# Windowed attention and two MLP stages: softmax denominators inverted at 128x4 and spread afterwards, other shares of the copies, other places for weight loads and first mixes

### What does this kernel compute?

```python
def _attn_ref(q, k, v, n_global, n_local):
    scores = np.matmul(q, k.transpose(0, 1, 3, 2)) / np.sqrt(D)
    rel = pos[:, None] - pos[None, :]
    is_global = pos[None, :] < int(n_global)
    is_local = (rel >= 0) & (rel < int(n_local))
    keep = is_global | is_local
    dist = np.where(is_global & ~is_local, float(n_local), np.abs(rel))
    scores = np.where(keep, scores - slopes[:, None, None] * dist, -1e9)
    a = np.exp(scores - np.max(scores, axis=-1, keepdims=True))
    a = a / (np.sum(a, axis=-1, keepdims=True) + 1e-09)
    return np.matmul(a, v)

def _moe_ref(x, mu_k, mu_r, w_k, w_v, w_r):      # w_k 512x1024, w_v 1024x512, w_r 512x512
    xk = mu_k * x + (1.0 - mu_k) * x_prev        # x_prev: x one position earlier
    xr = mu_r * x + (1.0 - mu_r) * x_prev
    k = np.maximum(xk @ w_k, 0.0)
    return 1.0 / (1.0 + np.exp(-(xr @ w_r))) * (k * k @ w_v)

def _moe2_ref(x, g_ln, w_ch1, w_ch2):            # w_ch1 512x2048, w_ch2 2048x512
    xn = (x - mu) / np.sqrt(var + 1e-06) * g_ln
    return x + np.maximum(xn @ w_ch1, 0.0) @ w_ch2
```

### What does the change do?

The sums plus 1e-9 stay 128x4 on GpSimd (`den`), and VectorE inverts them at that size. GpSimd then spreads the inverses to 128x256 (`recip`), a cell later than before in its own order; TensorE transposes them into PSUM, and ScalarE copies them to `scale_x`, ahead of the exponentials of each step. Of the two `pT` copies of a cell ScalarE takes the first and VectorE the second; before, ScalarE took both in even cells and one in odd cells. The q and k tiles of a cell come by one transfer. The loads of the first three weight units are issued behind cells 8, 11 and 14 and no longer all behind cell 16; ScalarE rounds them in steps 14, 17 and 20 (before: 18, 20, 22). The first four mixes stand in steps 12, 15, 18 and 21 (before: 17, 18, 19, 20). On the host the q and k arrays are laid out as one.

```diff
@@ -66,13 +66,12 @@
-        q_cell = [ab(f"q_cell{i}", [P, HB]) for i in range(4)]
-        k_cell = [ab(f"k_cell{i}", [P, KW]) for i in range(4)]
+        qk_cell = [ab(f"qk_cell{i}", [P, HB + KW]) for i in range(4)]
         v_cell = [ab(f"v_cell{i}", [P, 3, 2, D]) for i in range(4)]
         ntop, total = ab("ntop", [P, 2, 4]), ab("total", [P, 2, 4])
-        den, scale_x = [ab(f"den{i}", [P, 4, D]) for i in range(2)], ab("scale_x", [P, HB])
+        den, recip, scale_x = ab("den", [P, 2, 4]), [ab(f"recip{i}", [P, 4, D]) for i in range(2)], ab("scale_x", [P, HB])
         rel = ab("rel", [P, W])
@@ -147,7 +146,7 @@
         STEPS = CELLS + 3
-        MIX_AT = (17, 18, 19, 20)
+        MIX_AT, WEIGHTS_AFTER, WEIGHTS_AT = (12, 15, 18, 21), (8, 11, 14), (14, 17, 20)
@@ -162,14 +161,8 @@
-        def den_view(c):
+        def spread_view(c):
             return bank[:, O_BANK[c % 2], HB:2 * HB]
-
-        def on_dve(c, j):
-            return j == 1 and c % 2 == 1
-
-        PT_ACT = [sum(not on_dve(m, j) for m in range(c + 1) for j in range(2)) for c in range(CELLS)]
-        PT_DVE = [sum(on_dve(m, j) for m in range(c + 1) for j in range(2)) for c in range(CELLS)]
@@ -368,8 +364,7 @@
                     sp.wait_ge(s_full[u], 2 * (c - 3))
-            sp.dma_start(q_cell[c % 4][:, :], q_cells[c]).then_inc(d_qk[c % 4], 16)
-            sp.dma_start(k_cell[c % 4][:, :], k_cells[c]).then_inc(d_qk[c % 4], 16)
+            sp.dma_start(qk_cell[c % 4][:, :], qk_cells[c]).then_inc(d_qk[c % 4], 16)
             if c >= 4:
@@ -391,13 +386,24 @@
                 load_cell(sp, c)
-                if c == 16:
-                    for u in range(NW):
-                        load_unit(sp, u)
+                if c in WEIGHTS_AFTER:
+                    load_unit(sp, WEIGHTS_AFTER.index(c))
             branch(sp, load_flag(sp), general_sync)
+
+        def pool_den(po, c):
+            po.wait_ge(probs_done, 4 * c + 4)
+            if c >= 2:
+                po.wait_ge(spread, c - 1)
+            po.tensor_scalar(den[:, c % 2, :], total[:, c % 2, :], 1e-9, None, ALU.add).then_inc(den_done, 1)
+
+        def pool_spread(po, c):
+            po.wait_ge(recip_done, c + 1)
+            if c >= 2:
+                po.wait_ge(spread_full, c - 1)
+            po.tensor_copy(recip[c % 2][:, :, :], den[:, c % 2, :].unsqueeze(2).broadcast_to([P, 4, D])).then_inc(spread, 1)
@@ -416,12 +422,11 @@
             for c in range(CELLS):
-                po.wait_ge(probs_done, 4 * c + 4)
-                if c >= 2:
-                    po.wait_ge(den_full, c - 1)
-                po.wait_ge(den_done, c)
-                po.tensor_scalar(den[c % 2][:, :, :], total[:, c % 2, :].unsqueeze(2).broadcast_to([P, 4, D]), 1e-9, None, ALU.add).then_inc(den_done, 1)
-            po.wait_ge(den_done, CELLS)
+                pool_den(po, c)
+                if c >= 1:
+                    pool_spread(po, c - 1)
+            pool_spread(po, CELLS - 1)
+            po.wait_ge(spread, CELLS)
             pool_weights(po, 0)
@@ -430,13 +435,13 @@
         def pe_scores(pe, c):
-            pe.wait_ge(d_qk[c % 4], 32 * (c // 4 + 1))
+            pe.wait_ge(d_qk[c % 4], 16 * (c // 4 + 1))
             if c:
                     head = slice(u * D, (u + 1) * D)
-                    pe.matmul(score_view(j, u), q_cell[c % 4][head, j * P:(j + 1) * P], k_cell[c % 4][head, j * P:j * P + WG], start=True, stop=True
+                    pe.matmul(score_view(j, u), qk_cell[c % 4][head, j * P:(j + 1) * P], qk_cell[c % 4][head, HB + j * P:HB + j * P + WG], start=True, stop=True
                               ).then_inc(s_full[u], 1)
@@ -447,29 +452,27 @@
                 pe.wait_ge(probs_done, 4 * c + 2 * j + 2)
-                if c and on_dve(c - 1, j):
-                    pe.wait_ge(pT_dve, PT_DVE[c - 1])
-                elif c:
-                    pe.wait_ge(pT_act, PT_ACT[c - 1] - (1 if j == 0 and not on_dve(c - 1, 1) else 0))
+                if c:
+                    pe.wait_ge(pT_dve if j else pT_act, c)
                 for u in range(2):
-        def pe_den(pe, c):
-            pe.wait_ge(den_done, c + 1)
-            for j in range(2):
-                ins = pe.transpose(den_view(c)[:, j * P:(j + 1) * P], den[c % 2][:, 2 * j:2 * j + 2, :].rearrange("p u d -> p (u d)"), ident[:, :])
-            ins.then_inc(den_full, 1)
-
-        def pe_weighted(pe, c):
-            pe.wait_ge(d_v[c % 4], 16 * (c // 4 + 1))
-            pe.wait_ge(pT_act, PT_ACT[c])
-            if PT_DVE[c]:
-                pe.wait_ge(pT_dve, PT_DVE[c])
+        def pe_spread(pe, c):
+            pe.wait_ge(spread, c + 1)
             if c >= 2:
             for j in range(2):
+                ins = pe.transpose(spread_view(c)[:, j * P:(j + 1) * P], recip[c % 2][:, 2 * j:2 * j + 2, :].rearrange("p u d -> p (u d)"), ident[:, :])
+            ins.then_inc(spread_full, 1)
+
+        def pe_weighted(pe, c):
+            pe.wait_ge(d_v[c % 4], 16 * (c // 4 + 1))
+            if c >= 2:
+                pe.wait_ge(xT_done, c - 1)
+            for j in range(2):
+                pe.wait_ge(pT_dve if j else pT_act, c + 1)
                 (_, near), (_, other) = chunks(j)
@@ -596,7 +599,7 @@
                 if 0 <= i - 2 < CELLS:
-                    pe_den(pe, i - 2)
+                    pe_spread(pe, i - 2)
             branch(pe, chosen, general_tensor)
@@ -623,21 +626,24 @@
-        def act_pT(ac, c, j):
-            ac.wait_ge(pT_full, 2 * c + j + 1)
+        def act_pT(ac, c):
+            ac.wait_ge(pT_full, 2 * c + 1)
             if c >= 2:
                     ac.wait_ge(pv_done[u], c - 1)
-            ac.activation(pT[2 * (c % 2) + j][:, :, :, :], pT_view(j), ACT.Copy).then_inc(pT_act, 1)
+            ac.activation(pT[2 * (c % 2)][:, :, :, :], pT_view(0), ACT.Copy).then_inc(pT_act, 1)
+
+        def act_scale(ac, c):
+            ac.wait_ge(spread_full, c + 1)
+            if c:
+                ac.wait_ge(xT_done, c)
+            ac.activation(scale_x[:, :], spread_view(c), ACT.Copy).then_inc(scale_done, 1)
             ac.activation(whi[u % NW], raw[u % NW][:, :], ACT.Copy).then_inc(w_hi, 1)
-
-        def x_ready(blk, c):
-            return blk * PAIRS + NP + c + 1
@@ -711,16 +717,17 @@
             for i in range(STEPS + 1):
+                if 0 <= i - 3 < CELLS:
+                    act_scale(ac, i - 3)
                 if i < CELLS:
                     act_exp(ac, i, 1)
-                for j in range(2):
-                    if 0 <= i - 1 < CELLS and not on_dve(i - 1, j):
-                        act_pT(ac, i - 1, j)
+                if 0 <= i - 1 < CELLS:
+                    act_pT(ac, i - 1)
                 if i == 6:
                     chosen = load_flag(ac)
-                if i in (18, 20, 22):
-                    act_weights(ac, (i - 18) // 2)
+                if i in WEIGHTS_AT:
+                    act_weights(ac, WEIGHTS_AT.index(i))
                 if i in MIX_AT:
@@ -779,19 +786,20 @@
-        def dve_pT(ve, c, j):
-            ve.wait_ge(pT_full, 2 * c + j + 1)
+        def dve_recip(ve, c):
+            ve.wait_ge(den_done, c + 1)
+            d = den[:, c % 2, :]
+            ve.reciprocal(d, d).then_inc(recip_done, 1)
+
+        def dve_pT(ve, c):
+            ve.wait_ge(pT_full, 2 * c + 2)
             if c >= 2:
                     ve.wait_ge(pv_done[u], c - 1)
-            ve.tensor_copy(pT[2 * (c % 2) + j][:, :, :, :], pT_view(j)).then_inc(pT_dve, 1)
+            ve.tensor_copy(pT[2 * (c % 2) + 1][:, :, :, :], pT_view(1)).then_inc(pT_dve, 1)
             blk, b, hp = cell_at(c)
-            ve.wait_ge(den_full, c + 1)
-            if c:
-                ve.wait_ge(xT_done, c)
-            ve.reciprocal(scale_x[:, :], den_view(c)).then_inc(scale_done, 1)
             for u in range(2):
@@ -929,8 +937,13 @@
                     dve_maximum(ve, i)
-                if 0 <= i - 1 < CELLS and on_dve(i - 1, 1):
-                    dve_pT(ve, i - 1, 1)
+                if 0 <= i - 1 < CELLS:
+                    dve_recip(ve, i - 1)
+                    dve_pT(ve, i - 1)
+                if i in MIX_AT:
+                    dve_mix(ve, 0, MIX_AT.index(i), 1)
+                if i - 1 in MIX_AT:
+                    dve_mix_lo(ve, 0, MIX_AT.index(i - 1), 1)
                 for n in (2 + 2 * i, 3 + 2 * i):
@@ -940,10 +953,6 @@
                     chosen = load_flag(ve)
-                if i in MIX_AT:
-                    dve_mix(ve, 0, MIX_AT.index(i), 1)
-                if i - 1 in MIX_AT:
-                    dve_mix_lo(ve, 0, MIX_AT.index(i - 1), 1)
             branch(ve, chosen, general_vector)
```

More of the change, by code:

```diff
@@ L16, with windowed_attention_mlp @@
 NEG_DIST = 2.0 ** 60
-def windowed_attention_mlp(nc, q, k, v, q_cells, k_cells, v_cells, n_global, n_local, mu_k, mu_r, w_k, w_v, w_r, g_ln, w_ch1, w_ch2, out):
+def windowed_attention_mlp(nc, q, k, v, qk_cells, v_cells, n_global, n_local, mu_k, mu_r, w_k, w_v, w_r, g_ln, w_ch1, w_ch2, out):
     B, H, S, D = q.shape
```

(14 more changed lines are left out.)

### Where does the old version spend its time?

One profiled execution on the slowest core, in us unless ns is written; L12 is line 12 of the kernel. 1 busy time (PEld: TensorE's weight loads), 2 busy tenths in 40 slices (PEclk: granted clock), 3 DMA queues, 4 the chain that ended last, 5 costly groups with the idle time before them and its releaser, 6 DMA issues.

```text
span 584.2 us, 7597 instructions
## 1 busy us (share of the span) xinstructions
PE 540.1 (92%) x2760; PEld 435.6 (75%) x2760; DVE 256.8 (44%) x539; ACT 261.8 (45%) x506; POOL 210.6 (36%) x114
## 2 busy tenths in 40 slices
PE   4778776669999999999999999999999999999997
PEld 3656554557888878888888887888888888888886
DVE  6788876667618851331002796123234302322002
ACT  4555765554837763452221675545323222443210
POOL 2112211033443444343434433434434343434431
PEclk9899997789999999999999999999999999999999
DMA  5333472103233223233232432222332223432311
GB/s 162 101 112 108 116 240 71 50 1 112 75 105 103 77 78 104 72 108 97 83 108 86 166 109 73 90 91 76 104 107 74 100 81 110 144 108 77 104 37 72
DMA packets 55191, 56.85 MB, mean 97 GB/s; under 512 B 4464, under 2 KB 47472, under 8 KB 55152
## 3 DMA queue, kind: packets, MB, share of 16 engines
q1 hardware_dynamic: 51552, 53.19, 29.7%
q10 hardware_dynamic: 3600, 3.16, 1.6%
HBM read 53.19 MB, written 3.15 MB: 96 GB/s over the span
## 4 chain that ended last, share of the span: by engine, by line
PE 84%; DVE 6%; issue 4%; ACT 3%; DMA 1%; DVEq 0%; SPq 0%; ACTq 0%
PE bank L522 13%; PE bank L577 8%; PE bank L509 8%; PE bank L576 8%; PE bank L511 8%; PE bank L580 8%; PE bank L514 5%; PE bank L516 5%; PE bank L538 4%; PE bank L541 4%; PE bank L537 4%; PE bank L476 3%; PE bank L439 3%; PE bank L456 3%; DVE scale_x L794 2%
## 5 line engine op out<-in xcount | busy, mean ns | idle before, releaser
L406 POOL TENSOR_TENSOR wlo<-raw,whi 128x1024 fp32r<-128x1024 f32 x78 | 188.4, 2416 | 255.3 <-PE bank L522 146.0
L637 ACT ACTIVATE whi<-raw 128x1024 fp32r<-128x1024 f32 x78 | 82.3, 1056 | 90.3 <-PE bank L580 90.3
L836 DVE SCALAR_TENSOR_TENSOR up_lo<-bank,up_hi 128x512 fp32r<-128x512 f32 x48 | 33.2, 692 | 109.3 <-ACT up_hi L688 109.3
L509 PE MATMUL bank<-z_hi,whi 128*128 128x512 f32 x192 | 75.9, 395 | 0.0
L577 PE MATMUL bank<-whi,up_lo 128*128 128x512 f32 x192 | 75.7, 394 | 0.0
L576 PE MATMUL bank<-whi,up_hi 128*128 128x512 f32 x192 | 75.6, 394 | 0.0
L511 PE MATMUL bank<-z_lo,whi 128*128 128x512 f32 x192 | 75.6, 394 | 0.0
L580 PE MATMUL bank<-wlo,up_hi 128*128 128x512 f32 x192 | 75.5, 393 | 0.0
L624 ACT ACTIVATE probs<-probs,ntop 128x232 f32<-128x232 f32 x96 | 45.7, 476 | 52.0 <-DVE ntop L779 52.0
L688 ACT ACTIVATE up_hi<-bank 128x512 fp32r<-128x512 f32 x48 | 28.7, 597 | 75.1 <-PE bank L522 75.1
L423 POOL TENSOR_SCALAR den<-total 128x256 f32<-128x256 f32 x24 | 20.6, 858 | 105.5 <-ACT probs L624 90.1
(11 more groups left out here) (94 smaller groups left out, 833.7 us busy)
## 6 DMA issues: line engine op xcount, KB each, us to landing
raw<-in_moe_w_ch SPq DMA_DIRECT2D x48, 512.0 KB, 3.5
raw<-in_moe_w_k SPq DMA_DIRECT2D x12, 512.0 KB, 3.4
raw<-in_moe_w_v SPq DMA_DIRECT2D x12, 512.0 KB, 3.7
v_cell<-in_v_cells SPq DMA_DIRECT2D x24, 192.0 KB, 2.4
k_cell<-in_k_cells SPq DMA_DIRECT2D x24, 180.0 KB, 3.0
q_cell<-in_q_cells SPq DMA_DIRECT2D x24, 128.0 KB, 2.6
raw<-in_moe_w_r SPq DMA_DIRECT2D x6, 512.0 KB, 3.7
out<-x_tok ACTq DMA_DIRECT2D x12, 256.0 KB, 2.3
```

Source lines behind the costliest of these rows:

```text
L406: po.tensor_tensor(wlo[u % 2][:, :], raw[u % NW][:, :], whi[u % NW].bitcast(F32), ALU.subtract).then_inc(w_lo, 1)
L509: pe.matmul(o, hi[:, a], z_hi[:, c, :], start=c == 0, stop=False, skip_group_check=True)
L637: ac.activation(whi[u % NW], raw[u % NW][:, :], ACT.Copy).then_inc(w_hi, 1)
```

### How long did it take before?

| what | value |
|---|---|
| time, median of 3 runs | 587.42 us (586.4 to 587.67) |
| the profiled execution's own time | 585.97 us |
| its span in the trace | 584.2 us |
| mean granted clock of TensorE | 0.976 |
| busy: PE, PEld, DVE, ACT, POOL | 540.1, 435.6, 256.8, 261.8, 210.6 us |

### What happened to the run time?

Change in run time: -4.2%.

| | before | after |
|---|---|---|
| time, median | 586.91 us (585.82 to 587.67) | 562.00 us (561.04 to 562.46) |
| the profiled execution's own time | 585.97 us | 561.04 us |
| its span | 584.2 us | 559.2 us |
| mean granted clock of TensorE | 0.976 | 1.00 |

The times are of runs side by side on one chip. The ratio is 0.9575, 95% interval 0.9553 to 0.9596: the change takes 24.9 us off. The two spans differ by 25.0 us.

The account below looks back on a forecast made before the run. The prediction bounded attention by a ScalarE-VectorE loop of about 3.7 us: 37 + 51 + 6 = 94 us instead of 116.4, saving 22, less 2 for waits. It forecast 567.5 us, range 562 to 574.

Parts of the forecast that it names:

- VectorE paces the stage: Attention ahead of the matrix stages: VectorE sets 4.24 us per plain cell, 1.75 us of it one 128x256 reciprocal.
- The new limit: Attention cells after the change: copy 0.35, product and first minimum about 0.8, exponentials 1.9, pT 0.58, about 3.7 us.
- Weights and mixes: Attention cells sharing weights or mixes: eleven, each about 0.9 us longer, instead of five that cost 3.3 more.
- eleven cheap steps against five dear ones: Attention cells with mixes or weights: eleven at about 0.9 us extra after, against five at 3.3 us extra before.
- The sum of 94 us for the stage: Attention, first to last wide product: ten plain steps 37, eleven mixed 51, two draining 6; 94 us instead of 116.4.
- the 2 us held back: Attention stage: 2 us taken off the saving of 22 for waits between engines that the sum leaves out.
- The way to the other side: Attention cells: TensorE granted half its clock throughout, 6.5 us a step, 150 us instead of 116, giving 620; slower 0.03.
- The joined q and k transfer saves nothing: Attention cell loads: one joined q and k transfer per cell saves nothing, since those loads run ahead.

### Why the direction and the mechanism were right and the time was not

The main cause of the outcome is the 128x256 reciprocal that left VectorE. With it alone put back into the changed kernel that took 586.73 us, where the changed one takes 562.0 and the kernel before 586.91; with it alone changed in the kernel before, 566.19 us. (On the chip of the 586.73 and 566.19 us the kernel before took 586.3 to 595.6 us, and the changed kernel with the old places of weights and mixes 561.83.) What each step of the prediction was worth:

- **VectorE paces the stage, and a reciprocal of 1.75 us is the heaviest part of it: right, but for one wait.** In a plain pair of cells, 8.48 us, VectorE of the kernel before stood idle once, 0.79 us, for TensorE's transposes; the products ahead of them started at 61.54 us, when ScalarE's two pT copies had ended at 61.44. So the pair's loop went through all three engines, with VectorE nearly full; with the wide reciprocal back and a pT copy on VectorE in every cell, it was full, at 4.10 us a cell. At 128x4 the reciprocal takes 0.17 us. Each further column costs (1751 - 173) / 252 = 6.3 ns, if it makes no difference that the wide one read PSUM and the small one SBUF; the 128x256 product takes 0.42 us in all. The Trainium skill, "VectorE: DVE Perf Modes", section "First, the fixed hardware budget", says that the reciprocal is an iterative division with a repeat count of 8, where an addition needs one slice. The trace agrees in kind: the product costs 423 / 256 = 1.7 ns per column with all its fixed time.
- **The new limit is a loop through ScalarE and VectorE of about 3.7 us: right.** It was added up from the copy (0.35), VectorE's product and first minimum (0.8), four exponentials (1.9) and the pT copy (0.58), and it came out at 3.65 us in every plain step. With both pT copies on ScalarE in every other cell, such a step took 4.13 us and the kernel 567.67 us, although VectorE had less to do: that shows that the loop goes through ScalarE. The terms make 3.63 us. Single terms were off and cancelled: in the chain of waits the pT copy and the `scale_x` copy count 0.48 and 0.28 us, each about 0.09 below its duration (0.575 and 0.366), the part on VectorE 0.89 and the exponentials 2.00. The Trainium skill, "ScalarE: Activation LUTs", section "What ACT_TABLE_LOAD costs", says that ScalarE's instructions back to back overlap by about 93 ns; the trace agrees (a pT copy starts at 40.54, lasts 0.57, and the next copy starts at 41.02). An instruction's share of a loop is the distance to its successor's start, not its duration.
- **Weights and mixes cost about 0.9 us in each of eleven steps: right in size, and nearly the same in the old places.** They cost 9.5 us in all, and 9.0 us with the old places put back, where the kernel took 561.83 us. The prediction set eleven cheap steps against five dear ones as if the new places had a part in that; they have none. Six late steps took 41.7 us in the kernel before, up to 8.0 us each, and 32.4 us, up to 6.1 us each, with its reciprocal alone changed. So most of what made them dear was the wide reciprocal, which stood behind VectorE's wait for ScalarE's half of each mix, and the rest several pieces in one step. With the wide reciprocal back and the new places kept, a step with a mix took 6.45 us instead of 4.56.
- **The sum of 94 us for the stage was 3.6 us too long, and the 2 us held back did not exist: this is the step that failed.** The stage before was read right, 116.4 us from first to last wide reciprocal and 116.3 from first to last product. After the change it measures 90.35 us from product to product: ten plain steps 36.5 (37 had been put down), eleven shared ones 49.6 (51), the two that drain, in which no new cell starts, 4.2 (6). The largest error inside the sum is the drain. There are no exponentials and minima in it, the loop that sets 3.65 us is gone, and what is left is TensorE's short chain at full clock: 2.64 and 1.60 us. Those terms alone make 26 us of saving where 22 were counted. The 2 us taken off for waits between the engines had no row behind them, and the loop showed none beyond its terms: it closed at 3.65 us where they made 3.7.
- **The end of the products was taken for the end of the stage: a second error, of the other sign.** The next stage starts when TensorE is done, not when VectorE's last product is. The kernel before had its last product 2.7 us behind TensorE's first matrix unit (136.85 and 134.12 us); in the changed one it is 0.8 us (109.98 and 109.18). So the products end 26.9 us earlier (26.0 from the shorter stage, 0.9 from a first product that came sooner), but TensorE's units start 24.9 us earlier. All in all 24.9 us were saved and 19.9 forecast, which put the time, 562.0 us, at the very foot of the range (562 to 574) instead of near 567.5. Of the 5.0 us between them 3.6 are the sum, 2 what was held back, and about 1 went the other way here; the rest is rounding.
- **The way to the other side, TensorE at half its clock in every cell: did not come.** TensorE was busy for 9.03 of the 10 us from 40 to 50 us, 3.3 us in a 3.65 us step, and the granted clock stayed at 1.00 all through. The clock counts only where TensorE is on the chain. With the old places it was 0.86 from 70 to 100 us, beside the loop, and the time was the same within 0.2 us. In the kernel before it was half at one early step and in the drain, on the chain of waits, and there it cost an estimated 2.9 us (groups of 1.98, 1.91, 1.34 and 1.91 us instead of 1.10 and 1.02), which the changed kernel has back within its 24.9 us. With the wide reciprocal put back, 1.4 us of it returned, in the drain. Why the clock stayed full in the changed kernel's drain is not shown: TensorE stood idle for 2.06 us ahead of it, and so it did with the old shares of the pT copies, where the clock fell to half.
- **The joined q and k transfer saves nothing: not contradicted.** With two transfers the kernel took 560.81 us, if anything less, and the difference in its trace is 0.1 us of span.

The new shares of the pT copies had no price in the prediction, only a place in the loop. They are worth 5.7 us (567.67 against 562.0 us), and only beside the small reciprocal. With the wide one, VectorE has all of a plain step filled, and there the changed shares, places and transfer together left the time within 1% of the kernel before (ratio 0.9952, 0.9917 to 0.9987).

The reading of the waits has one trap here. In the steps with a rounding of weights, the waits of VectorE in the changed kernel (us in all, times, longest) name TensorE:

```profile
DVE xT L806 <- PE bank L479: 6.7, 3, 2.2
```

The timeline of all engines in one such step says otherwise:

```profile
60.77 0.75 PE L479 MATMUL bank<-pT,v_cell 128*64 128x128 f32 x10
...
64.58 1.04 ACT L646 ACTIVATE whi<-raw 128x1024 fp32r<-128x1024 f32 x1
...
64.82 1.10 PE L479 MATMUL bank<-pT,v_cell 104*64 104x128 f32 x16 [0.50 <-ACT pT L634]
65.53 0.36 ACT L640 ACTIVATE scale_x<-bank 128x256 f32<-128x256 f32 x1
...
66.02 0.43 DVE L806 TENSOR_TENSOR xT<-bank,scale_x 128x256 f32<-128x256 f32 x1 [2.23 <-PE bank L479]
```

The product at 66.02 us is that of cell 12 (the first, at 19.63 us, is cell 0's). Its weighted sum is the group at 60.77 us, done 4.5 us before; the group at 64.82 is cell 13's. What came last is ScalarE's `scale_x` copy at 65.53, held up by the 1.04 us of weights rounded ahead of it. The cost of a rounding is what it takes of ScalarE's time, 0.95 us from its start to the start of the copy.

### What carries over to other kernels?

Follow one step round its loop and count only distances from start to start on the chain; an operation on it costs that distance in each step, wherever in the stage it is put, and one beside it is free as long as it fits. An expensive function of few distinct values is worked out before they are spread. The copy that the spreading then needs has a price too: on ScalarE it was 0.28 us of every step, and on VectorE it was not tried. Where a stage ends, count the drain by itself, without the terms of the loop, and up to the instruction that the next stage waits for; and take nothing off a sum for waits that no row shows.

### What did the runs show of the hardware?

- By the profile, GpSimd spread 128x4 to 128x256 in 401 ns as a plain copy and in 859 ns with the addition of 1e-9 in it; the addition on 128x4 took 233 ns. Splitting made GpSimd's part shorter as well (634 ns).
- The kernel before took between 585.8 and 595.6 us from execution to execution, with a mean granted clock of 0.977 in a short one (586.04) and 0.957 in the longest; the executions of each kernel with the small reciprocal lay within 2.6 us of one another, at 0.99 and more. In the one trace of the kernel before (585.97 us), half a clock on the chain of waits makes 2.9 us, in an early step and in the drain. How much of its longer executions is the clock was not taken apart.
- With both pT copies on ScalarE in every other cell, the first step of the drain took 2.17 us at full clock in one run (with q and k by two transfers and the old places) and, in another, 3.66 us where TensorE's clock was granted at half for most of it: sixteen products 1.10 or 1.97 us, eight transposes 1.09 or 1.71 us.
- The form of a transfer at the very start of a kernel moved another queue's small transfers: the two of 1 KB landed 3.4 us after their issue beside separate q and k transfers and 4.4 us beside joined ones.
